# Transposes and the row product of a fused attention and MoE kernel, on two halves of the TensorE array

## What was changed

Every transpose of the attention loop, which was one instruction on all 128 array rows, becomes two. Each takes 64 partitions of the tile as stationary operand and a 64-wide piece of the identity as moving operand, and writes 64 columns. The first half goes to one bank of a two-bank tensor, the second to the other. `to_rows` is split by head in the same way. Copies out read the two banks with one access pattern. The probabilities of a whole step (both heads) now fill the ring before one group of copies empties it. The main queries and keys are turned at the end of a pair in the O banks, all eight tiles at once; only their tails still go through the ring. The loop of TensorE has four pairs to a pass.

```diff
-    RW = P + 2 * (w_gate.shape[1] + 1)
+    RW = DH + w_gate.shape[1] + 2
...
+            def halves_turned(banks, at, src):
+
+                for r in range(2):
+                    last = pe.transpose(banks[:, BANK * r + at:BANK * r + at + HALF], src[own(r)], ident[own(r), HALF * r:HALF * r + HALF])
+                return last
...
+            def qk_turned(n, par):
+
+                pe.sem_inc(turns_begun, 1)
+                for z in range(2 * FULL):
+                    last = halves_turned(o_banks, HALF * z, qk_nat[:, par, z].rearrange("p h d -> p (h d)"))
...
-                    last = pe.transpose(t[:, P * j:P * j + P], src[:, P * j:P * j + P], ident[:])
+            def probs_t(s, n):
+
+                pe.wait_ge(p_done, exps_before(n, s + 1))
...
+                            last = halves_turned(ring_banks, HALF * k, probs(s, h)[:, at:at + P])
...
-            def probs_v(n, par, units):
+            def probs_v(n, par):
...
+                if turns(n):
+                    pe.wait_ge(qk_evac, QC * n + 2 * QC)
...
-                    last = pe.matmul(to, o_t[:, P * i:P * i + P], w, start=True, stop=True)
+                for i in range(QT):
+                    for h in range(2):
+                        last = pe.matmul((O_MAIN, O_TAIL)[h][:, RW * i:RW * i + RW], o_t[own(h), P * i:P * i + P],
+                                         w_route[own(h), hp, :], start=True, stop=True)
```

The order of a pair on TensorE after the change, with its waits:

```diff
+                    pe.wait_ge(pt_evac, copies_before(n, 0))
                 if turns(n):
+                    tails_turned(n + 2, par)
+                probs_t(0, n)
                 scores(2, n, par)
                 if not first:
+                    probs_v(n - 1, 1 - par)
+                pe.wait_ge(pt_evac, copies_before(n, 1))
                 if turns(n):
                     pe.wait_ge(qk_evac, QC * n + QC + 1)
+                probs_t(1, n)
+                if not first:
+                    probs_v_tail(n - 1)
                 scores(JOINT, n, par)
+                pe.wait_ge(pt_evac, copies_before(n, 2))
+                probs_t(2, n)
                 if not last:
                     scores(0, n + 1, 1 - par)
+                if not first:
+                    to_rows(n - 1, hp)
+                pe.wait_ge(pt_evac, copies_before(n, JOINT))
+                probs_t(JOINT, n)
                 if not last:
                     scores(1, n + 1, 1 - par)
+                if turns(n):
+                    if not first:
+                        pe.wait_ge(head_part_done, n + 1)
+                    qk_turned(n + 2, par)
```

VectorE and ScalarE follow this order:

```diff
     # VectorE, a pair
                 pt_out(1, n, par, first)
-                maxima(JOINT, n)
                 if not first:
                     sums(n - 1, 1 - par)
+                maxima(JOINT, n)
                 pt_out(2, n, par, first)
                 if not last:
                     maxima(0, n + 1)
-                pt_out(JOINT, n, par, first)
-                if not last:
-                    maxima(1, n + 1)
                 if not first:
                     x_out(n - 1)
                     x_tail_out(n - 1)
                     logits_part(n - 1)
+                pt_out(JOINT, n, par, first)
+                if not last:
+                    maxima(1, n + 1)
     # ScalarE, a pair
                 exps(1, n, par, first)
                 if turns(n):
-                    act.wait_ge(pt_evac, TURNS * n + 2)
-                    qk_out(0, n + 2, par, RING[1][:, 3 * P:])
+                    tails_out(n + 2, par)
                 exps(2, n, par, first)
                 if not first:
                     o_out(n - 1)
-                if turns(n):
-                    qk_out(1, n + 2, par, RING[0])
                 exps(JOINT, n, par, first)
-                if turns(n):
-                    qk_out(2, n + 2, par, RING[1])
                 if not last:
                     exps(0, n + 1, 1 - par, False)
+                if turns(n):
+                    main_out(0, n + 2, par)
+                    main_out(1, n + 2, par)
```

More of the change, by code:

```diff
@@ L72, in program @@
             bank += [score_banks[z][:, 0:BANK], score_banks[z][:, BANK:]]
-        bank += [ctx.enter_context(nc.psum_tensor(f"bank{i}", [P, BANK], F32)) for i in range(5, 7)]
+        o_banks = ctx.enter_context(nc.psum_tensor("bank5_6", [P, 2 * BANK], F32))
+        bank += [o_banks[:, 0:BANK], o_banks[:, BANK:]]
         bank += [ring_banks[:, BANK:]]
@@ L283, in program @@
         route_zero = sem("route_zero")
+        route_ident = sem("route_ident")
         v_zero = sem("v_zero")
@@ L297, in program @@
         qk_tr = sem("qk_tr")
+        turns_begun = sem("turns_begun")
         qk_evac = sem("qk_evac")
@@ L305, in program @@
         o_evac = sem("o_evac")
-        x_main = sem("x_main")
         x_tr = sem("x_tr")
@@ L314, in program @@
         O_MAIN, O_TAIL = bank[5], bank[6]
-        IN_MAIN = 3
-        TAIL_AT = [HALF + RW * z for z in range(QT - IN_MAIN)]
         CHUNKS = ["tails", "q", "k"]
         QC = len(CHUNKS)
+        Q_TAILS = 2 * 3 * HALF
         TILES_OF = [[0, 1], [2], [3], [FULL]]
@@ L326, in program @@
         EXPS = sum(EXPS_OF)
-        TURNS = 2 * JOINT + 1
+        TURNS = STEPS_IN
+        COPIES_OF = [3, 2, 2, 1]
+        COPIES = sum(COPIES_OF)
         MAXIMA = STEPS_IN
@@ L346, in exps_before, with copies_before, halves @@
             return EXPS * n + sum(EXPS_OF[:s]) + (EXPS_OF[s] // 2 * h if s < STEPS_IN else 0)
-        def turns_before(n, s, h=0):
-            return TURNS * n + 2 * s + h
+        def copies_before(n, s):
+            return COPIES * n + sum(COPIES_OF[:s])
+        def halves(banks):
+            return banks[:].rearrange("p (r c) -> p r c", r=2)
         def probs(s, h):
@@ L484, in _ @@
             sp.wait_ge(route_zero, 1)
[L485 to L491, removed]
+            sp.dma_start(w_route[:, :, DH:DH + E], w_gate.rearrange("(t p) e -> p t e", p=P)).then_inc(small_loaded, 16)
+            sp.dma_start(w_route[:, :, DH + E], w_skip.rearrange("(t p) -> p t", p=P),
+                         allow_slow_non_contiguous=True).then_inc(small_loaded, 16)
             sp.wait_ge(zeros_set, 1)
@@ L586, in _ @@
             pool.wait_ge(route_zero, 1)
-            pool.tensor_tensor(w_route[:, :, 0:P], ident[:].unsqueeze(1).to_broadcast([P, KD, P]),
-                               zero_c[:].unsqueeze(2).to_broadcast([P, KD, P]), ALU.add)
+            pool.tensor_tensor(w_route[0:HALF, :, 0:DH], ident[0:HALF, 0:DH].unsqueeze(1).to_broadcast([HALF, KD, DH]),
+                               zero_c[0:HALF, :].unsqueeze(2).to_broadcast([HALF, KD, DH]), ALU.add).then_inc(route_ident, 1)
+            pool.wait_ge(route_ident, 1)
+            pool.tensor_tensor(w_route[HALF:, :, 0:DH], ident[HALF:, HALF:P].unsqueeze(1).to_broadcast([HALF, KD, DH]),
+                               zero_c[HALF:, :].unsqueeze(2).to_broadcast([HALF, KD, DH]), ALU.add).then_inc(route_ident, 1)
+            pool.wait_ge(route_ident, 2)
             pool.drain().then_inc(const_ready, 1)
@@ L726, in qk_chunk, with tails_turned @@
                 turn(qk_nat[:, par], c, t).then_inc(qk_tr, 1)
+            def halves_turned(banks, at, src):
+                for r in range(2):
+                    last = pe.transpose(banks[:, BANK * r + at:BANK * r + at + HALF], src[own(r)], ident[own(r), HALF * r:HALF * r + HALF])
+                return last
+            def tails_turned(n, par):
+                for z in range(2):
+                    pe.wait_ge(qk_loaded[par][z], 24 * n + 24 * par)
+                pe.sem_inc(turns_begun, 1)
+                src = qk_nat[:, par, 2 * FULL].rearrange("p h d -> p (h d)")
+                halves_turned(ring_banks, Q_TAILS, src).then_inc(qk_tr, 1)
+            def qk_turned(n, par):
+                pe.sem_inc(turns_begun, 1)
+                for z in range(2 * FULL):
+                    last = halves_turned(o_banks, HALF * z, qk_nat[:, par, z].rearrange("p h d -> p (h d)"))
+                    if z == FULL - 1:
+                        last.then_inc(qk_tr, 1)
+                last.then_inc(qk_tr, 1)
             def scores(s, n, par, first=False):
@@ L761, in scores @@
                 last.then_inc(s_done, 1)
[L763 to L772, removed]
-                    last = pe.transpose(t[:, P * j:P * j + P], src[:, P * j:P * j + P], ident[:])
-                last.then_inc(pt_tr, 1)
-            def probs_v(n, par, units):
[L779 to L783, removed]
+            def probs_t(s, n):
+                pe.wait_ge(p_done, exps_before(n, s + 1))
+                pe.sem_inc(turns_begun, 1)
+                k = 0
+                for h in range(1 if s == JOINT else 2):
+                    for i in TILES_OF[s]:
+                        for j in range(QT if i == FULL else i + 1):
+                            at = score_at(i) + P * j
+                            last = halves_turned(ring_banks, HALF * k, probs(s, h)[:, at:at + P])
+                            k += 1
```

(142 more changed lines are left out.)

## What the kernel has to compute

```python
def _attn_ref(q, k, v):                       # (4, 8, 576, 64)
    scores = (1.0 / np.sqrt(D)) * np.matmul(q, k.transpose(0, 1, 3, 2))
    mask = (pos[:, None] // 64) >= (pos[None, :] // 64)
    scores = np.where(mask, scores, -1000000000.0)
    attn = np.exp(scores - scores.max(-1, keepdims=True))
    attn = attn / (attn.sum(-1, keepdims=True) + 1e-09)
    return np.matmul(attn, v)

x = attn_out.transpose(0, 2, 1, 3).reshape(B * S, H * D)      # (2304, 512)
# MoE: rows with x @ w_skip > 0 go to expert argmax(x @ w_gate):
#   out = x + softmax_gate * (relu(x @ w1[e]) @ w2[e]); the others stay x
# MLP: h = x @ w_in; g = max(h, 0) + alpha * min(h, 0); out = g @ w_out
```

## Where the time went without the edit

| what | value |
|---|---|
| median of 3 runs | 857.71 us |
| the profiled execution's own time | 859.01 us |
| its span, first to last instruction | 857.2 us |
| mean granted TensorE clock | 0.973 |
| TensorE matmul (PE) busy | 798.2 us, 93% |
| TensorE weight load (PEld) busy | 691.5 us, 81% |
| VectorE (DVE) busy | 439.5 us, 51% |
| ScalarE (ACT) busy | 250.6 us, 29% |
| GpSimd (POOL) busy | 205.9 us, 24% |

### Its profile

The page is one execution under the profiler, slowest core; times in us unless marked ns, Lnnn a source line. Parts: engine busy times, 40 slices in busy tenths (PEclk is TensorE's granted clock), DMA queues, the critical chain, the costliest instruction groups (busy, mean ns, idle before and its releaser), DMA issues.

```text
span 857.2 us, 15050 instructions
## 1 busy us (share of the span) xinstructions
PE 798.2 (93%) x5201; PEld 691.5 (81%) x5202; DVE 439.5 (51%) x834; ACT 250.6 (29%) x617; POOL 205.9 (24%) x226
## 2 busy tenths in 40 slices
PE   6989899999649999999869999999999999999997
PEld 5666666667549989989759889989999999999996
DVE  3767677777763444226454644443444444444442
ACT  4555555555223333133311121111112112112111
POOL 6535445352011143015068930000001001000000
PEclk9999999999859999999969999999999999999999
DMA  5445646443647776149433211002002002000001
GB/s 125 121 129 142 164 108 179 112 132 102 206 136 262 245 246 231 49 158 332 160 98 99 74 33 41 0 0 73 0 0 73 0 0 73 0 0 37 1 1 37
DMA packets 89353, 85.29 MB, mean 100 GB/s; under 512 B 62960, under 2 KB 64112, under 8 KB 88816
## 3 DMA queue, kind: packets, MB, share of 16 engines
q1 hardware_dynamic: 80672, 57.02, 22.2%
q0 software_dynamic: 4208, 14.95, 6.0%
q10 hardware_dynamic: 4448, 13.01, 4.3%
HBM read 64.78 MB, written 20.19 MB: 99 GB/s over the span
## 4 chain that ended last, share of the span: by engine, by line
PE 88%; DMA 3%; DVE 3%; ACT 3%; issue 2%; SPq 1%; DVEq 0%; POOLq 0%; ACTq 0%
PE bank L990 23%; PE bank L1001 23%; PE bank L938 9%; PE bank L952 8%; PE bank L773 5%; PE bank L750 5%; PE bank L785 5%; PE bank L813 3%; PE bank L718 2%; PE bank L744 2%; DMA w_sb<-in_moe_w_dram 1%; PE bank L795 1%; ACT raw_t L1058 1%; ACT raw_t L1060 1%; PE bank L976 1%
## 5 line engine op out<-in xcount | busy, mean ns | idle before, releaser
L1550 DVE TENSOR_SCALAR g_sb<-bank,alpha_sb 128x384 f32<-128x384 f32 x96 | 59.3, 618 | 214.7 <-PE bank L990 214.4
L1194 ACT CAST g_hi<-g_sb 128x384 fp32r<-128x384 f32 x96 | 49.4, 514 | 322.9 <-DVE g_sb L1552 322.9
L990 PE MATMUL bank<-u_hi,wi_hi 128*128 128x384 f32 x384 | 130.5, 340 | 1.4 <-DVE u_lo L1523 1.4
L990 PE MATMUL bank<-u_hi,wi_lo 128*128 128x384 f32 x384 | 130.5, 340 | 0.0
L990 PE MATMUL bank<-u_lo,wi_hi 128*128 128x384 f32 x384 | 130.0, 339 | 0.0
L1001 PE MATMUL bank<-wo_hi,g_hi 128*128 128x512 f32 x285 | 111.7, 392 | 1.3 <-DVE g_lo L1556 1.3
L1001 PE MATMUL bank<-wo_lo,g_hi 128*128 128x512 f32 x285 | 112.6, 395 | 0.0
L1001 PE MATMUL bank<-wo_hi,g_lo 128*128 128x512 f32 x285 | 112.3, 394 | 0.0
L938 PEld LDWEIGHTS bank<-rows_t,w_sb 128*128 128x128 f32 x832 | 97.0, 195 | 2.6 <-DVE rows_t L1465 1.5
L938 PE MATMUL bank<-rows_t,w_sb 128*128 128x128 f32 x832 | 97.3, 279 | 1.1 <-DVE rows_t L1465 1.1
L1077 ACT ACTIVATE p_sb<-bank,neg_max 128x128 f32<-128x128 f32 (+2 forms) x144 | 77.9, 550 | 34.2 <-DVE neg_max L1239 34.2
(11 more groups left out here) (189 smaller groups left out, 1227.9 us busy)
## 6 DMA issues: line engine op xcount, KB each, us to landing
w_sb<-in_moe_w_dram ACTq DMA_DIRECT2D x6, 2048.0 KB, 7.9
w_sb<-in_moe_w_dram SPq DMA_DIRECT2D x6, 2048.0 KB, 10.1
w_sb<-in_moe_w_dram SPq DMA_DIRECT2D x16, 512.0 KB, 4.1
v_nat<-in_v_dram SPq DMA_DIRECT2D x32, 128.0 KB, 2.4
y_out<-in_moe_w_out_dram POOLq DMA_DIRECT2D x16, 256.0 KB, 2.9
out_dram<-y_out SPq DMA_DIRECT2D x16, 256.0 KB, 2.7
qk_nat<-in_q_dram SPq DMA_DIRECT2D x30, 128.0 KB, 3.6
qk_nat<-in_k_dram SPq DMA_DIRECT2D x30, 128.0 KB, 2.7
```

The source lines that it names most:

```text
L990: last = pe.matmul(dst, w[:, j, P * f:P * f + P], u[:, j, :], start=z == 0, stop=z == len(terms) - 1)
L1194: act.copy(g_hi[:, f % GB, :], g_sb[:, f % 2, :]).then_inc(g_hi_done, 1)
L1550: dve.tensor_scalar(g, a, 0.0, alpha_sb[:, f:f + 1], ALU.min, ALU.mult).then_inc(neg_done, 1)
```

## Forecast, written ahead of the run

TensorE sets attention's pace at 13.6 us a pair; up to 3.1 us could go, but VectorE and its handovers then bind at 11.3 us. Saving 2.3 us over 15 pairs gives 34 us: 824 us, range 806 to 848.

## Measured

The kernel now needs 3.5% less time.

The kernel after the change took 828.06 us (median of 4 runs, 827.46 to 829.99) against 859.12 us for the kernel before beside it: a ratio of 0.9645, 95% interval 0.9612 to 0.9679, or 31 us less. The profiled executions have spans of 826.5 and 857.2 us. Nearly all of it comes from attention.

What follows compares the result with a forecast made beforehand.

Steps and rivals of the forecast that it cites:

- Half transposes at half the price: Attention loop, TensorE: 34 transposes a pair each lose 0.055 us when halved, 1.9 us a pair.
- The stationary load doesn't bind for the transposes: Attention transposes: the stationary load, 140 ns against 187 ns for an ordinary 128-column load, is taken not to bind.
- the strongest way to the other side: Attention: loads hold half pairs at 0.12 us, VectorE's copies add 0.7 us a pair; 868 us; slower given 0.08.
- The wait of 1.07 us a pair: TensorE's idle time before probability transposes, released by ScalarE's query and key copies; moving these from the ring removes most.
- VectorE and its handovers take over: Attention loop: with the ring emptied as a whole, VectorE and its handovers set the pace, 11.3 us a pair.
- The sum of 3.1 us a pair: Attention, TensorE: savings from transposes, row product and removed wait, up to 3.1 us, leaving TensorE needing 10.4 us.
- a guess about VectorE: Attention: VectorE already works 9.5 us a pair, unchanged in volume; 11.3 us expected, 2.3 us less.
- The row product: Attention, TensorE: its ten instructions, 0.134 us apart, lose about 0.2 us a pair, since their ordinary loads stay.
- Fifteen pairs: Attention: the saving of 2.3 us a pair counted over 15 pairs, giving 34 us.

## Afterwards

### Why the prediction was right

**The outcome.** The kernel went from 859.12 to 828.06 us (ratio 0.9645, 0.9612 to 0.9679), and the prediction was 824 us with a range of 806 to 848. Two causes of like size made it. The new order took ScalarE's copies of queries and keys out from in front of the transposes: with the transposes made whole again and all else as after the change, a pair takes 12.35 us instead of 13.59 and the kernel 843.33 us. The half transposes, two at a time, bring a pair from 12.35 to 11.28 us. The first figure holds the halved row product too, and the old order with half transposes was not run.

**Half transposes at half the price: right.** The prediction took 0.055 us less for each of 34 transposes, 1.9 us a pair, from products of 64 columns on column halves of the array (128*64) that started 28 ns apart. The price carried over to row halves (64*128). Measured, half transposes start 32 ns apart, 64 ns for a tile that had cost 0.12 us. TensorE's work fell from 49.01/50 x 12.35 = 12.1 us a pair with whole transposes to 45.54/50 x 11.28 = 10.3 us, by 1.8 us.

**The stationary load doesn't bind for the transposes: right, on thin ground.** That loads of 128 stationary columns keep each pair of halves at the old 0.12 us was the condition of the strongest way to the other side (868 us). The ground given was that such a load lasts 140 ns against 187 for an ordinary one, which says little of how close two loads can follow each other. Sixteen loads of 64x128 keep the weight path busy for 0.58 us though one lasts 140 ns, so two loads for the same half of the array start (0.58 - 0.14)/15 x 2 = 59 ns apart. The Trainium skill says in "TensorE: Matmul & The Clock Gate", Part 3, that weight loads overlap work in the array only when their row groups differ. The traces don't bear that out: in the kernel before, six transposes on all 128 rows started about 0.12 us apart, each with a load of its own, though a load lasts 140 ns and a transpose 279 ns. The Trainium skill gives in "TensorE: Matmul & The Clock Gate", under "LDWEIGHTS (loading the stationary operand)", the columns over 1.2 as nanoseconds for a load, whatever the rows: an estimate of 107 ns for 128 columns, by which the change would have saved almost nothing on a transpose. The 59 ns measured here decide against that figure as the spacing of float32 transposes' loads. The ordinary loads of the halved row product are spaced otherwise: twenty took 1.21 us with 189 ns for one, which is (1.21 - 0.19)/19 x 2 = 107 ns between two for the same half. Its products of 74 columns started as far apart as that, which fits a limit by the loads there, though no run separates it.

**The wait of 1.07 us a pair goes: right, mostly.** With whole transposes in the new order TensorE still waits 0.24 us a pair, now for VectorE's copy of the router's part. The rest of that kernel's 1.24 us is the shorter row product (1.29 instead of 1.51 us) and less than 0.2 us that no run separates, such as what the loop of four pairs may give.

**VectorE and its handovers take over: right in the period, half right in the path.** The prediction said that VectorE and its handovers would set the pace at 11.3 us a pair, and 11.28 was measured, with 10.3 us of TensorE work and 9.4 us of VectorE work in it. The 11.3 was not worked out from any term, so that it came this close is luck. Neither engine's sum is the limit. The pair's path is one stretch of TensorE of 7.0 us, from turning queries and keys to the joint scores, and then one of VectorE of 4.1 us, from the joint maxima to the router copy. Three additions show this. In TensorE's stretch, 0.52 us of added products lengthened a pair by 0.48 us. Beside it, where TensorE waits for VectorE anyway, 0.53 us of the wait was used up and the pair grew by 0.01 us. In VectorE's stretch, 0.73 us of added copying lengthened it by 0.46 us, and the other 0.26 us went into time that VectorE had lost ahead of its scaling.

**What halved work was worth: the term that was mis-sized.** The sum of 3.1 us a pair counted saved TensorE work at full price and was then cut to 2.3 us by a guess about VectorE. Of the 1.8 us that the half transposes save, 1.07 us reached the path; the transposes of the joint step and those of step 2, as long as they are short, lie beside it, and ahead of the turned tails TensorE has a gap of 0.13 us that whole transposes leave out. The row product was given 0.2 us and took 0.22 us less. With it whole again, together with VectorE's older scalings of its result, TensorE worked 0.5 us a pair more, but the kernel took 824.78 us, ratio 0.9629 (0.9598 to 0.9661): no gain from halving it in the final order. VectorE's single scaling waits for the whole product, where the older form began after three of five tiles: 0.18 us of idle time a pair ahead of that scaling, against none.

**Fifteen pairs: too many.** 15 x 2.3 = 34 us was forecast and 31 us came. Twelve periods of the loop gave 12 x 2.32 = 27.8 us (from the first to the thirteenth row-sum reduction, 163.04 us before and 135.20 us after), and the rest of attention only 2.3 us more. The last two pairs turn no queries and keys, so one of the last periods is 11.16 us before and 10.93 us after, a gain of 0.2 us. Also, the last product with the values took 1.4 us longer in the profiled execution after the change; that is told at the end.

### What to carry to other kernels

Where a transpose or a product with few moving columns is a steady cost, look whether the array can be split by rows: here eight float32 tiles of 128x128 went from about 0.12 to 0.064 us each, at the price that each tile lies in two banks, and that the ring is filled and emptied as a whole. Take the saving only for what lies on the path of one period: follow the chain of waits once round, mark which engine holds it where, and price the work beside it at nothing as long as it fits into the wait there (0.78 us a pair here). Before an engine's output is merged into one larger instruction downstream, ask what the first of the smaller ones could have started on.

### What had not been expected of the hardware

At the end of attention the product of the last pair with the values took 3.79 us in the profiled execution after the change and 2.37 us before. It waited 1.40 us there for the values of the last pair, whose load is issued beside a transfer of 2816 KB. The busy times of the engines in that stretch of the kernel after, and of the same product before:

```profile
192.90:196.80 3.90, 3.88 (x26) 1.75 (x28) 2.90 (x10) 0.04 (x1) 0.00 (x0) 0.63 1.03 387
```

```profile
224.50:227.00 2.50, 2.49 (x27) 1.60 (x29) 2.36 (x5) 0.08 (x1) 0.00 (x0) 1.00 1.03 384
```

The granted clock has a mean of 0.63 there, between its levels of 2.4 and 1.2 GHz, and 1.00 before. The DMA load is alike (387 and 384 GB/s). It is no steady effect of the new order: in all five variants of the kernel after that were run (whole transposes, whole row product, three with added work), which issue the same transfer there, the product took 2.37 or 2.38 us at a granted clock of 1.00, with 365 to 368 GB/s. With the row product whole, for one:

```profile
191.17 2.37 PE L818 MATMUL bank<-p_t,v_nat 128*64 128x512 f32 x16 [0.55 <-DVE head_part L1350]
```

What sets the slow execution apart in these traces is the idle time of TensorE ahead of the product: 1.40 us for the late values, against 0.92 us before and 0.37 to 0.55 us in the five variants. One slow sample doesn't show that the idle time lowered the clock, and no run was made to find out. The late values and the slow product cost that execution about 2.4 us against the variants, 1.4 us of it in the product.
